# The first head's keys on two queues, split by ScalarE and VectorE in column groups, and its first queries in a transfer of their own

**Profile.** The page is one execution under the profiler, slowest core; times in us unless marked ns, Lnnn a source line. Parts: engine busy times, 40 slices in busy tenths (PEclk is TensorE's granted clock), DMA queues, the critical chain, the costliest instruction groups (busy, mean ns, idle before and its releaser), DMA issues.

```text
span 713.3 us, 12882 instructions
## 1 busy us (share of the span) xinstructions
PE 691.3 (97%) x5068; PEld 676.3 (95%) x5068; DVE 389.7 (55%) x569; ACT 372.1 (52%) x619; POOL 354.4 (50%) x372
## 2 busy tenths in 40 slices
PE   6989999999999999999999989999999999999998
PEld 6888999899999999999988989988999999999997
DVE  1889898744411274551079999995543023654401
ACT  1977888745532344433158868875654234434420
POOL 5787776034444444344687677740444342544441
PEclk9999999999999999999999999999999999999999
DMA  8337241113223223222917426020223322322221
GB/s 228 75 94 166 49 119 31 31 33 101 76 88 91 75 75 89 76 87 91 238 69 166 111 56 165 3 60 1 81 83 90 86 76 61 104 78 87 78 73 66
DMA packets 28508, 62.51 MB, mean 88 GB/s; under 512 B 3744, under 2 KB 3872, under 8 KB 28448
## 3 DMA queue, kind: packets, MB, share of 16 engines
q1 hardware_dynamic: 27008, 59.26, 30.4%
q10 hardware_dynamic: 1440, 2.43, 0.9%
HBM read 59.31 MB, written 2.36 MB: 86 GB/s over the span
## 4 chain that ended last, share of the span: by engine, by line
PE 84%; DVE 7%; POOL 3%; ACT 2%; DMA 1%; issue 1%; SPq 0%; POOLq 0%; DVEq 0%; ACTq 0%
PE ps L712 20%; PE ps L710 20%; PE ps L709 20%; PE ps L651 8%; PE ps L638 6%; PE ps L628 5%; PE ps L629 5%; DVE prob L458 3%; DVE big_lo L465 2%; DMA k_raw<-in_kT 1%; POOL kt L254 1%; DVE xt_lo L499 1%; ACT big_hi L319 1%; PE ps L661 1%; ACT prob L324 1%
## 5 line engine op out<-in xcount | busy, mean ns | idle before, releaser
L291 POOL TENSOR_TENSOR w_lo<-w_raw,w_hi 128x512 fp32r<-128x512 f32 x136 | 180.2, 1325 | 281.5 <-ACT w_hi L313 277.4
L709 PE MATMUL ps<-xt_hi,w_hi 128*128 128x288 f32 x640 | 178.5, 294 | 0.0
L710 PE MATMUL ps<-xt_lo,w_hi 128*128 128x288 f32 x640 | 178.0, 294 | 0.0
L712 PE MATMUL ps<-xt_hi,w_lo 128*128 128x288 f32 x640 | 137.0, 295 | 0.0
L313 ACT CAST w_hi<-w_raw 128x512 fp32r<-128x512 f32 x136 | 83.5, 614 | 84.9 <-PE ps L712 80.4
L710 PE MATMUL ps<-big_lo,w_hi 128*128 128x288 f32 x448 | 124.5, 294 | 0.0
L709 PE MATMUL ps<-big_hi,w_hi 128*128 128x288 f32 x448 | 124.3, 292 | 0.0
L709 PEld LDWEIGHTS ps<-xt_hi,w_hi 128*128 128x128 f32 x640 | 120.2, 188 | 0.2
L710 PEld LDWEIGHTS ps<-xt_lo,w_hi 128*128 128x128 f32 x640 | 120.2, 188 | 0.1
L458 DVE TENSOR_SCALAR_CACHE_REDUCE prob<-ps 128x1152 f32<-128x1152 f32 x72 | 97.5, 1355 | 30.9 <-PE ps L629 28.0
L324 ACT ACTIVATE prob<-prob,neg_max 128x1152 f32<-128x1152 f32 x72 | 91.0, 1263 | 28.2 <-DVE prob L458 28.0
(11 more groups left out here) (64 smaller groups left out, 906.4 us busy)
## 6 DMA issues: line engine op xcount, KB each, us to landing
w_raw<-in_w_stream SPq DMA_DIRECT2D x136, 256.0 KB, 2.6
k_raw<-in_kT SPq DMA_DIRECT2D x32, 288.0 KB, 5.1
q_raw<-in_qT SPq DMA_DIRECT2D x32, 288.0 KB, 6.5
v_raw<-in_v SPq DMA_DIRECT2D x16, 288.0 KB, 7.6
out_x<-prob ACTq DMA_DIRECT2D x8, 288.0 KB, 2.1
ident<-in_eye ACTq DMA_DIRECT2D x1, 64.0 KB, 1.8
gain<-in_rms_g ACTq DMA_DIRECT2D x1, 2.0 KB, 3.9
```

The source lines that it names most:

```text
L291: g.tensor_tensor(w_lo[:, s, :], w_raw[:, s, :], w_hi[:, s, :].bitcast(F32), ALU.subtract).then_inc(pool_self.sem, 1)
L709: mm(dst[:, half], wh, x_h[:, half], start=start, stop=False)
L710: mm(dst[:, half], wh, x_l[:, half], start=False, stop=False)
L712: done = mm(dst[:, half], wl, x_h[:, half], start=False, stop=stop)
```

**Starting point.**

- time, median of 3 runs: 712.87 us (712.7 to 713.05)
- the profiled execution's own time: 715.09 us
- span of the profiled execution: 713.3 us
- PE busy: 691.3 us (97%)
- DVE / ACT / POOL busy: 389.7 / 372.1 / 354.4 us
- chain that ended last, by engine: PE 84%, DVE 7%, POOL 3%, ACT 2%, DMA 1%, issue 1%
- ScalarE cast `w_hi<-w_raw` 128x512 (L313), mean: 614 ns
- `ident` issued, and its landing after that: 0.73 us, 1.8 us
- second head's keys issued from, longest landing of `k_raw` in the first 40 us: 4.02 us, 7.8 us

**Task.**

```python
q_pool = q.reshape(B, H, S // 2, 2, D).mean(axis=3)      # B=2, H=8, S=1152, D=64
scores = (1 / sqrt(D)) * q_pool @ k.T
attn = softmax(scores)
x = (attn @ v)                                           # (B*S/2, H*D) = (1152, 512)
h = x @ w_in                                             # 512 -> 2048
x = softplus(h) @ w_out                                  # 2048 -> 512
xn = x / sqrt(mean(x * x) + 1e-6) * rms_g
out = (silu(xn @ w_gate) * (xn @ w_val)) @ w_out2        # 512 -> 1536 -> 512
```

**Patch.** The first head of the kernel gets a loading routine of its own. SyncE issues its first 128 queries, then the keys for partitions 0 to 63, then the other queries and the values; ScalarE issues the keys for partitions 64 to 127, ahead of the identity matrix and the gains. ScalarE casts the first head's keys in three groups of 384 columns and VectorE subtracts each group's high part; TensorE's first score tile waits group by group. GpSimd no longer splits these keys: it begins with the first 128 queries. The number of warm-up products goes from 22 to 15, and ScalarE's wait for the gains moves to just ahead of their first use. All other heads are loaded and split as before.

```diff
@@ -43,7 +43,7 @@
 SLOT_X = {3: 0, 5: 1}
-WARM_UP = 22
+WARM_UP = 15
 BANK = 512
@@ -166,6 +166,8 @@
         q_in, k_in, v_in = ([ch(f"{x}_in{par}") for par in range(2)] for x in "qkv")
+        q0_in, first_hi, first_lo = ch("q0_in"), ch("first_hi"), ch("first_lo")
+        first_in, first_split, first_apart = k_in[0].also(), first_lo.also(), first_lo.also()
         raw_free = ch("raw_free")
@@ -199,6 +201,17 @@
+            def load_first():
+                for half in (slice(0, D), slice(D, P)):
+                    sp.dma_start(q_raw[half, 0, :, 0:P], queries(0)[:, :, 0:P]).then_inc(q0_in.sem, 16)
+                sp.dma_start(k_raw[0:D, 0, :], kT[0:D, :]).then_inc(k_in[0].sem, 16)
+                for half in (slice(0, D), slice(D, P)):
+                    sp.dma_start(q_raw[half, 0, :, P:Q], queries(0)[:, :, P:Q]).then_inc(q_in[0].sem, 16)
+                sp.dma_start(v_raw[:, 0, :, :].rearrange("p j d -> p (j d)"), v[0:P, :]).then_inc(v_in[0].sem, 16)
+
+            def queries(g):
+                return qT[g * D:(g + 1) * D, :].rearrange("p (a q) -> p a q", a=2)
+
             def load_head(b, h, par):
@@ -214,10 +227,13 @@
-            sp.sem_inc(raw_free.sem, 2)
+            sp.sem_inc(raw_free.sem, 1)
             sp.sem_inc(wraw_free.sem, WR)
             for b in range(B):
-                load_head(b, 0, 0)
+                if b == 0:
+                    load_first()
+                else:
+                    load_head(b, 0, 0)
                 load_head(b, 1, 1)
@@ -265,13 +281,20 @@
-            def split_pair():
-
-                split_k(0)
+            def split_pair(first=False):
+
+                if first:
+                    pool.wait_ge(kq_free.sem, kq_free.more())
+                    k_in[0].more(2 * 16)
+                    pool.wait_ge(q0_in.sem, q0_in.more(2 * 16))
+                else:
+                    split_k(0)
                 for t0, t1 in ((0, 1), (1, 2), (2, FULL)):
...
                         pool.sem_inc(kq_ready.sem, 1)
+                    if first and t0 == 0:
+                        pool.wait_ge(q_in[0].sem, q_in[0].more(2 * 16))
@@ -282,6 +305,8 @@
                     pool.sem_inc(kq_ready.sem, 1)
+                if first:
+                    pool.wait_ge(first_apart.sem, first_apart.more(NG))
                 pool.sem_inc(raw_free.sem, 1)
@@ -296,9 +321,9 @@
             pool.sem_inc(v_free.sem, 2)
-            for _ in range(B):
-                for _ in range(H // 2):
-                    split_pair()
+            for b in range(B):
+                for i in range(H // 2):
+                    split_pair(first=b == 0 and i == 0)
                 for n in range(NW):
@@ -357,12 +382,16 @@
+            act.dma_start(k_raw[D:P, 0, :], kT[0:D, :]).then_inc(k_in[0].sem, 16)
             act.dma_start(ident[:, :], eye).then_inc(const_in.sem, 16)
...
             act.wait_ge(const_act.sem, const_act.more())
-            act.wait_ge(gain_in.sem, gain_in.more(16))
             act.sem_inc(y_done.sem, 1)
             a.preload_act_table_set("natural_log_exp_and_others")
+            act.wait_ge(first_in.sem, first_in.more(2 * 16))
+            for gi in range(NG):
+                cols = slice(gi * SC, (gi + 1) * SC)
+                a.copy(kt[:, 0, cols], k_raw[:, 0, cols]).then_inc(first_hi.sem, 1)
             for b in range(B):
@@ -390,6 +419,9 @@
                 act.wait_ge(log_free.sem, log_free.more(WR))
+
+                if b == 0:
+                    act.wait_ge(gain_in.sem, gain_in.more(16))
@@ -528,6 +560,12 @@
             dve.sem_inc(stored.sem, 16 * NF)
+            low = slice(D, P)
+            for gi in range(NG):
+                cols = slice(gi * SC, (gi + 1) * SC)
+                dve.wait_ge(first_hi.sem, first_hi.more())
+                d.tensor_tensor(kt[low, 0, cols], k_raw[low, 0, cols], kt[low, 0, cols].bitcast(F32),
+                                ALU.subtract).then_inc(first_lo.sem, 1)
             for _ in range(B):
@@ -614,13 +652,15 @@
-            def scores(k, dst=ps_s):
+            def scores(k, dst=ps_s, apart=False):
                 if k in (0, 1, 2, SHARED, SHARED + 1, SHARED + 2):
...
                 for gi in range(NG):
+                    if apart:
+                        pe.wait_ge(first_split.sem, first_split.more())
                     for par, t in heads:
@@ -661,7 +701,7 @@
-            def head_pair(first=False):
+            def head_pair(first=False, begin=False):
                 for k in range(NK):
@@ -669,7 +709,7 @@
                     else:
-                        scores(k)
+                        scores(k, apart=begin and k == 0)
                     if first and k == 2:
@@ -691,10 +731,10 @@
             keep_warm(WARM_UP)
-            for _ in range(B):
+            for b in range(B):
                 pe.wait_ge(o_free.sem, o_free.more(2))
                 pe.sem_inc(s_free.sem, 1)
-                head_pair(first=True)
+                head_pair(first=True, begin=b == 0)
                 for _ in range(1, H // 2):
```

**Effect.** New time over old: 0.9963, so close to no change.

The changed kernel takes 710.73 us (median of 17 runs, 709.71 to 711.88); the kernel before, beside it, 713.17 us (17 runs, 711.27 to 716.08). The ratio is 0.9963, 95% interval 0.9952 to 0.9974: 0.0037 x 713 us = 2.6 us faster, from 1.9 to 3.4 us by the interval; the two medians differ by 2.4 us. The profiled execution took 710.4 us, its span is 708.6 us.

A forecast was written before the change was run, and what follows sets the result against it. GpSimd's work at the start was taken to set the pace: 3.6 us gained at its second query tile, less a little for later loads and a slow clock stretch, gave 3.4 us and 709.5 us, range 708.5 to 711.2 us.

The forecast's parts named there:

- GpSimd would begin the second tile at 8.2 us, 3.6 us earlier: GpSimd's start: freed of 3.93 us of keys, it reaches the second query tile at 8.2 instead of 11.77 us.
- the predicted gain of 3.4 us: Whole kernel: 3.6 us at GpSimd's second tile, less a little for later loads and a slow clock stretch.
- the warm-up would run 4.5 us and the first scores start at 9.6 us: TensorE's start: identity lands about 5 us, 15 of 22 products take 4.5 us, first scores some 2.1 us earlier.
- the rival that the prediction named, half clock in the warm-up: TensorE's warm-up takes 9 us, first scores begin at 14 us, kernel about 715 us; chance of slower 0.04.
- the score tiles behind the first are gated by GpSimd: TensorE's later early score tiles: they wait for GpSimd, so most of the 3.6 us survives.
- all later work is carried along and nothing absorbed: After the start: three engines busy over 13.6 of 14.3 us from 25 to 39.3 us, so the shift carries through.

**Why the prediction came out right.**

**The main cause.** GpSimd's row of work at the start set the time. The two operations on the first head's keys, 1.15 and 2.61 us, left it, its second query tile started 2.95 us earlier (11.77 to 8.82 us), the loads of the second pair of heads went out 2.90 us earlier (28.86 to 25.96 us), and from 150 to 380 us every matmul was 2.7 us earlier. The time fell by 2.6 us of 713 us (interval 1.9 to 3.4 us). With the split moved alone, loads as before, the kernel was 2.0 us faster (1.1 to 3.0 us), and the work at 220 us came 1.4 us earlier; with the new transfers alone it was 1.1 us slower (0.1 to 2.1 us). With the rest of the queries ahead of SyncE's half of the keys, GpSimd's second tile came another 1.35 us earlier, TensorE's third score tile only 0.17 us, and the later work was another 0.7 us earlier.

The traces show two places where TensorE takes over GpSimd's hour. The first is the second pair's first score tile. In the kernel before it waits for GpSimd's signal; in the changed kernel TensorE arrives no earlier than the signal. The second is VectorE. Its operation of 4 elements per partition takes 0.16 us when GpSimd is not in its way, but in the kernel before it took 1.83 us at 46.49 us, and ended 0.03 us after GpSimd's subtraction. TensorE waited for what VectorE did next:

```profile
39.30 0.44 PE L628 MATMUL ps<-kt,qt_hi 128*128 128x384 f32 x1 [0.38 <-POOLq L274]
...
45.62 2.67 POOL L254 TENSOR_TENSOR kt<-k_raw,kt 64x1152 fp32r<-64x1152 f32 x1
...
46.49 1.83 DVE L471 TENSOR_SCALAR row_tmp<-row_sum 128x4 f32<-128x4 f32 x1
...
51.09 0.41 PE L661 MATMUL ps<-ident,inv_wide 128*128 128x128 f32 x2 [1.83 <-DVE o_t L488]
```

The changed kernel has the same at 43.78 us (1.80 us, TensorE's wait 1.39 us) and once more for the third pair. There, in the kernel before, the same operation took 0.16 us at 79.81 us, as GpSimd's work beside it ended at 79.85 us; in the changed kernel it took 1.36 us:

```profile
75.91 1.42 POOL L279 TENSOR_TENSOR vv<-v_raw,vv 128x576 fp32r<-128x576 f32 x1
75.99 1.36 DVE L503 TENSOR_SCALAR row_tmp<-row_sum 128x4 f32<-128x4 f32 x1
```

In all eight kernels that were traced, the small operation of the second pair ends 0.02 to 0.04 us after GpSimd's subtraction. So a TensorE that is early waits there, and one that is late loses nothing as long as its delay is shorter than that wait. No run moved GpSimd's subtraction away from VectorE's operation alone; that the one holds the other is read from these common ends.

**That GpSimd would begin the second tile at 8.2 us, 3.6 us earlier: right in kind, too large by 0.65 us.** The estimate counted the earliest landing of a transfer of queries, 5.3 us, from the old time of issue, 2.12 us, and added up to a microsecond. The new order issues the rest of the queries from 2.89 us, and the engine waits for the second of the two transfers, issued at 3.5 us: GpSimd began at 8.82 us, 5.3 us after that issue. The delay was right, the time it was counted from was not. With the old order of loads and the keys' split moved off GpSimd, it began on the queries at 8.77 us. This term of the sum was mis-sized and accounts for most of the difference between the predicted gain of 3.4 us and the measured 2.6 us.

The half of the keys issued by ScalarE did not widen the way in: the DMA engines were fully busy in both kernels at the start (DMA share 0.95 to 1.08 from 2 to 12 us), and with the new transfers alone the keys reached GpSimd at 6.96 us instead of 6.29 us. The Trainium skill says the same ("DMA: Bandwidth & Descriptors", "Rules for kernel authors"): transfers spread over issuing engines run on the same 16 DMA engines and interleave.

**That the warm-up would run 4.5 us and the first scores start at 9.6 us: wrong, and nearly without effect.** The 30 passes took 6.24 us and the first scores began at 11.37 us. The duration had been scaled from the whole warm-up before, as if it ran at one rate. It does not; the stretches of the warm-up in the kernel before and in the changed one show two rates:

```profile
2.60:5.80 3.20, 3.17 (x15) 3.20 (x16) 0.00 (x0) 0.71 (x1) 0.00 (x0) 1.00 1.02 246
5.80:9.30 3.50, 3.49 (x31) 3.30 (x30) 0.00 (x0) 0.57 (x1) 2.92 (x2) 1.00 1.03 253
```

```profile
5.40:10.90 5.50, 5.50 (x26) 5.50 (x27) 1.50 (x3) 1.34 (x3) 2.95 (x7) 1.00 1.05 241
10.90:11.60 0.70, 0.70 (x7) 0.70 (x7) 0.00 (x0) 0.00 (x0) 0.61 (x2) 1.00 1.07 244
```

Before, 15 passes in 3.2 us and then 31 in 3.5 us, a pass about 213 and then 113 ns (a pass on the border is counted twice). After, the slow rate held for 26 passes, 5.5 us. The two rates differ by a factor of 1.9, close to that of the two levels of the clock, 1.2 and 2.4 GHz; the column of the granted clock stands at 1.00 in all four stretches, so half clock is inferred from the counts. This is the rival that the prediction named, half clock in the warm-up, come true for most of it. It priced the warm-up at 9 us and the kernel at 715 us. The 9 us are twice a time that already had slow passes in it: 30 passes at 213 ns are 6.4 us. And TensorE's first scores are not the gate: with the identity matrix ahead of the keys the warm-up ended 2.5 us earlier and the time stayed (ratio 0.9960 against 0.9963), and with 22 warm-up products the third score tile was 1.26 us later, but the work at 220 us only 0.47 us (ratio 0.9968, the intervals overlap). The prediction also held that the score tiles behind the first are gated by GpSimd. In the changed kernel the third does not wait for GpSimd at all: it begins 2.3 us earlier than before, at 14.28 us, behind the late warm-up. The sum had the first scores 1.8 us too early without harm; it had no term for the wait that took up the difference, and that part was luck. By the Trainium skill ("TensorE: Matmul & The Clock Gate", "What's actually happening") the throttled clock is the default and activity releases it; the trace agrees, the slow rate stands at the start of both warm-ups.

**That all later work is carried along and nothing absorbed: right in outcome, wrong in its reason.** The prediction argued that from 25 to 39.3 us three engines are full, so a shift is carried through. What TensorE had gained by 30 us was only 2.1 us; it was 2.7 us at 41 us and 3.8 us at 70 us, and 2.6 to 2.7 us from 80 us on. GpSimd's own shift was 2.5 to 2.8 us from 38 to 83 us, and at 39 us and again at 78 us TensorE's was pulled to it, at the places shown above. With two added operations on GpSimd, 1.53 us, and a later landing, the loads were 2.4 us late and TensorE 2.8 us behind at 97 us, but the kernel lost only 0.9 us: 1.1 us came back at each passage from attention to the feed-forward stage, where a VectorE subtraction took 0.49 us in place of 1.57 us because it fell into a gap of GpSimd's work.

**What to carry to other kernels.**

Where one engine feeds several others through buffers that it also has to release, ask which row of work sends out the next loads: delaying TensorE's third tile by 1.3 us here delayed the later work by 0.5 us, and moving GpSimd's second tile 1.35 us forward with TensorE's third tile in place moved it 0.7 us forward. A tiny operation that takes ten times its usual time is worth a look at what the other engine is doing: here it was the place where one engine's delay passed to two others. When an operation is taken off an engine, the gain ends at the next thing the engine waits for, so the last of the transfers it needs has to be timed, not the first. And two profiled spans can differ by a clock stretch that has nothing to do with the change (2.0 of 4.7 us here): match the same instructions along both traces before a difference of spans is explained.

**What the runs showed of the hardware that was not expected.**

- The warm-up's length is not a property of the products alone: the same 30 passes took 6.24 us (from 5.38 us) in the changed kernel, 6.36 us (from 2.73 us) with the identity matrix issued first and, in the kernel with the queries ahead of the keys, 4.93 us (from 5.09 us). The column of the granted clock stands at 1.00 there throughout, so at the very start of an execution the rate has to be read from the counts of matmuls.
- VectorE and GpSimd held each other up. VectorE's operation on 128x4 took 0.16 us alone and, for the second pair of heads, 0.81 to 2.16 us beside a subtraction of GpSimd, ending 0.02 to 0.04 us after it; its subtraction of 128x320 took 0.49 or 1.57 us. VectorE's three subtractions of 64x384 took 1.50 us in the changed kernel, where GpSimd was idle during nearly all of them, and 2.38 us where GpSimd worked on the queries at the same time. GpSimd's cast of 128x256 took 0.59 us in that stretch instead of 0.41 us, its subtraction of 128x256 0.91 us instead of 0.74 us. The Trainium skill ("SBUF — State Buffer", "Who interferes with whom") says that a VectorE instruction with two SBUF inputs contends with a GpSimd instruction that reads SBUF; the trace agrees. In the kernel with the queries ahead of the keys this cost part of what the earlier queries gained: 1.35 us at GpSimd's second tile, 0.87 us at the next loads.
